# TensorE takes a step's products with V between the first head's transposes and the second head's scores

## The chip, the cores and the metric

The kernel runs on one core of one Trainium2 chip. The metric is device time in microseconds (us), the median of repeated runs.

## The reference

Attention with a cumulative decay, then two gated feed-forward layers, all float32. The change touches the attention alone.

```python
# q, k, v: (4, 8, 576, 64); s: (4, 8, 576)
scores = q @ k.T / sqrt(64)
cum = cumsum(maximum(s, 0), axis=-1)
scores = where(causal, -1e9, scores + minimum(-(cum[:, :, :, None] - cum[:, :, None, :]), 0))
scores = scores - max(scores)
attn = exp(scores); attn = attn / (sum(attn) + 1e-9)
x = (attn @ v)                       # reshaped to 2304 x 512
xn = x / rms(x) * g
x = (silu(xn @ w_gate) * (xn @ w_val)) @ w_out      # 512 -> 1536 -> 512
h = x @ w_in; out = (h - tanh(h)) @ w_out2          # 512 -> 2048 -> 512
```

## The kernel before

Attention goes over 4 batches of 20 steps; a step is one block of up to 128 queries (u = 0 to 4, with 1 to 5 blocks of keys) of a pair of heads. TensorE computes the scores of a step n into PSUM (SC), transposes the exponentials of step n-2 (PR into TP), and multiplies the transposed exponentials (PT) of step n-3 with V into OP. VectorE adds the mask and takes the extreme of the scores (`minima`), copies half of the transposed groups out of PSUM (`evacuate`), and scales OP into X (`output`), the latter for step n-4 at the end of its own step n. ScalarE takes the exponential, copies the other half of the groups and writes the reciprocal sums as a padding (`pad`), so that the transposes bring them along. With one group a head, the first head's group is ScalarE's and the second head's VectorE's. `values` waits for both copies of its step and for the `output` of two steps before its own. The feed-forward layers follow the attention, from about 232 us of the span on.

Of the kernel before, what the change touches and what calls it, by code (L numbers as in the profile page):

```python
# [36 lines left out]
T_LAG, V_LAG, O_LAG = 2, 3, 4  # L37
# [5 lines left out]
def q_block(u):  # L43

    start = 0 if u == 0 else PAD + P * (u - 1)
    size = PAD if u == 0 else P
    return start, size, start + size, u + 1
# [14 lines left out]
def groups_of(n, hh):  # L62

    turn, at = divmod(n, STEPS)
    return [(i + turn * NG, g) for i, (m, h, g) in enumerate(GROUPS) if (m, h) == (at, hh)]


def score_bank(u, hh):

    return 2 * hh if u == QB - 1 else 2 * (u % 2) + hh  # L70


def score_bank_free(n, hh):

    u = n % QB
    if u == 0:
        return 2 * n - 1
    if u == 1 or u == QB - 1 and hh == 0:
        return 2 * n - 2
    if u == QB - 1:  # L80
        return 2 * n
    return 2 * n - 3 + hh
# [41 lines left out]
def wait(eng, semaphore, count):  # L124

    if not isinstance(count, int) or count > 0:
        eng.wait_ge(semaphore, count)


def build(nc, qT, kT, v, s, w_up, w_down, g_col, out):  # L130
    ctx = ExitStack()
    with ctx:
# [854 lines left out]
        def _(pe):  # L987
# [3 lines left out]
            def scores(b, n, hh):  # L991

                p, u = n // QB, n % QB
                q0, z, nk, _ = q_block(u)
                j, k = p % 2, b * PAIRS + p
                if u == 0:
                    if hh == 0:
                        pe.wait_ge(decay_in[j], 16 * (2 * b + p // 2 + (4 if j == 0 else 1)))
                        wait(pe, qo_in[j], 16 * (2 * b + p // 2 + j))
                    if isinstance(b, int) and k == 0:  # L1000
                        for ready in (qo_first, klo_first, qlo_first):
                            pe.wait_ge(ready, hh + 1)
                    else:
                        pe.wait_ge(k_lo, 2 * k + hh - 1)
                        pe.wait_ge(q_lo, 2 * k + hh - 1)

                wait(pe, mins_done, b * 2 * STEPS + score_bank_free(n, hh))
                pe.nop(nofuse=True)
                bank, width = score_bank(u, hh), nk if nk <= BANK else nk // 2
                for i, a in enumerate(range(0, nk, width)):  # L1010
                    keys, sc = slice(a, a + width), SC[0:z, bank + i, 0:width]
                    pe.matmul(sc, QA[:, j, hh, q0:q0 + z], KA[:, j, hh, keys], start=True, stop=False)  # L1012
                    last = pe.matmul(sc, QO[0:D + 2, j, hh, q0:q0 + z], KD[0:D + 2, j, hh, keys],  # L1013
                                     start=False, stop=True)
                last.then_inc(scores_done, 1)

            def transposes(b, n, hh):
                _, z, _, _ = q_block(n % QB)
                pe.wait_ge(exp_done, b * 2 * STEPS + 2 * n + hh + 1)
                for g, ks in groups_of(n, hh):  # L1020

                    wait(pe, (evac_act, evac_dve)[g % 2], b * (NG // 2) + g // 2)
                    pe.nop(nofuse=True)
                    for i, j in reversed(list(enumerate(ks))):
                        if j == 0:
                            pe.wait_ge(pad_done, b * STEPS + n + 1)
                        last = pe.transpose(TP[:, g % 2, i * P:i * P + z],  # L1027
                                            PR[0:z, (b * STEPS + n) % 3, hh, j * P:(j + 1) * P], ident[0:z, 0:z])
                    last.then_inc(t_done, 1)

            def values(b, n):

                p, u = n // QB, n % QB
                z, nb = q_block(u)[1], q_block(u)[3]
                if u == 0:
                    pe.wait_ge(v_in[p % 2], 2 * 16 * (2 * b + p // 2 + 1))
                wait(pe, o_evac, b * STEPS + n - 1)
                done = groups_of(n, 1)[-1][0]
                pe.wait_ge(evac_act, b * (NG // 2) + done // 2 + 1)
                pe.wait_ge(evac_dve, b * (NG // 2) + (done + 1) // 2)  # L1040
                for j in range(nb):
                    for hh in range(2):
                        last = pe.matmul(OP[hh * D:(hh + 1) * D, n % 2, 0:z],  # L1043
                                  Vt[:, p % 2, j, hh * D:(hh + 1) * D],
                                  PT[:, (b * STEPS + n) % 3, hh, j * P:j * P + z], start=(j == 0), stop=(j == nb - 1))
                last.then_inc(pv_done, 1)

            def mean_square(c):
                pe.wait_ge(sq_sum, (c + 1) * (KT - 1))
                pe.matmul(MS, onesm[:], SQ[:, 0], start=True, stop=True).then_inc(ms_done, 1)  # L1050

            def batch(b, first=False, last=False):
                for n in range(STEPS):
                    scores(b, n, 0)
                    c = b - 1
                    if c in (0, 1) and n == MS_STEP[c]:
                        pe.wait_ge(o_evac, b * STEPS + n - V_LAG - 1)
                        mean_square(c)
                    if n >= T_LAG or not first:
                        transposes(b, n - T_LAG, 0)  # L1060
                    scores(b, n, 1)
                    if c in (0, 1) and n == MS_STEP[c]:
                        pe.wait_ge(ms_read, c + 1)
                    if n >= T_LAG or not first:
                        transposes(b, n - T_LAG, 1)
                    if n >= V_LAG or not first:
                        values(b, n - V_LAG)

            for b in range(B):
                batch(b, first=(b == 0), last=(b == B - 1))  # L1070
# [146 lines left out]
```

## Time and profile before

| | before |
|---|---|
| median of 3 runs | 1034.4 us (1034.01 to 1036.61) |
| profiled execution, its own time | 1032.04 us |
| its span | 1030.2 us |
| TensorE matmul busy | 997.0 us (97%) |
| VectorE busy | 755.7 us (73%) |
| ScalarE busy | 546.6 us (53%) |
| GpSimd busy | 577.5 us (56%) |
| granted TensorE clock, mean | 0.993 |

The profiled execution's time is what the runs measure; the span runs from its first to its last instruction. Matmuls are pipelined, and consecutive ones overlap in the records, so a busy TensorE is not one at its peak. The granted clock is given as a share of full speed.

### The profile page before, as it was taken

To read this page: it belongs to the slowest core of one execution; us is meant where nothing else is said; L and a number is where in the kernel's file an instruction comes from. 1 tells how busy PE (TensorE), PEld (TensorE's weight loads), DVE (VectorE), ACT (ScalarE), POOL (GpSimd) and SP (SyncE) were. 2 spreads that over 40 slices of the span, in tenths; PEclk is the share of its full clock that TensorE was granted. 3 is DMA by queue.
4 is the path that set the end of the run, shared out by engine and by line. 5 is a ranking of instruction groups with operands and counts; after the bars stand their busy time and mean duration, and the time that the engine had idled before them with its cause. 6 is when DMAs were issued, how large, how long until landed. Compare 5 with 4: busy or idle time off the path is not lost.

```text
span 1030.2 us, 18064 instructions
## 1 busy us (share of the span) xinstructions
PE 997.0 (97%) x6084; PEld 913.5 (89%) x6084; DVE 755.7 (73%) x1537; ACT 546.6 (53%) x1161; POOL 577.5 (56%) x560
## 2 busy tenths in 40 slices
PE   5999888999999999999999999999999999999998
PEld 4777666778999999999999999999889998899887
DVE  6888777887888768787767767688756977578543
ACT  5777676775554455543544435554444545455432
POOL 7985768892978018883058860299004980069300
PEclk9999989999999999999999999999999999999999
DMA  8443433411212212212122122112213222141122
GB/s 261 138 136 115 121 109 103 140 55 42 82 62 83 62 62 65 80 62 83 42 82 82 63 82 62 62 62 84 71 52 133 73 83 62 44 141 62 52 62 93
DMA packets 48099, 87.75 MB, mean 85 GB/s; under 512 B 5166, under 2 KB 14382, under 8 KB 48010
## 3 DMA queue, kind: packets, MB, share of 16 engines
q1 hardware_dynamic: 48010, 86.60, 26.6%
q8 instruction: 51, 0.84, 0.3%
q14 instruction: 38, 0.31, 0.1%
HBM read 77.28 MB, written 4.87 MB: 80 GB/s over the span
## 4 chain that ended last, share of the span: by engine, by line
PE 82%; DVE 2%; ACT 1%; issue 1%; POOL 0%; DVEq 0%; ACTq 0%
PE BK L1074 25%; PE BK L1076 25%; PE BK L1075 25%; PE OP L1043 2%; PE TP L1027 2%; PE SC L1012 1%; DVE PR L767 1%; ACT PR L531 1%; PE SC L1013 1%; DVE X L800 0%; DVE PT L789 0%; PE BK L1130 0%; DVE SQ L811 0%; POOL X L427 0%; ACT PR L551 0%
## 5 line engine op out<-in xcount | busy, mean ns | idle before, releaser
L1074 PE MATMUL BK<-XC,WU 128*128 128x384 f32 x840 | 281.7, 335 | 0.1
L1076 PE MATMUL BK<-XC,WU 128*128 128x384 f32 x840 | 280.7, 334 | 0.0
L1075 PE MATMUL BK<-XC,WU 128*128 128x384 f32 x840 | 280.6, 334 | 0.0
L397 POOL TENSOR_TENSOR ST<-ST 128x256 f32<-128x256 f32 x60 | 59.2, 986 | 296.2 <-DMA ST<-in_w_up 295.7
L858 DVE TENSOR_TENSOR WU<-ST,WU 128x512 fp32r<-128x512 f32 x177 | 173.8, 986 | 0.3 <-ACT WU L607 0.3
L1074 PEld LDWEIGHTS BK<-XC,WU 128*128 128x128 f32 x840 | 157.7, 188 | 1.2 <-issue 0.6
L1075 PEld LDWEIGHTS BK<-XC,WU 128*128 128x128 f32 x840 | 157.7, 188 | 0.3
L1076 PEld LDWEIGHTS BK<-XC,WU 128*128 128x128 f32 x840 | 157.7, 188 | 0.0
L663 ACT ACTIVATE WD<-WR 128x512 fp32r<-128x512 f32 x84 | 53.0, 631 | 168.7 <-PE BK L1076 168.7
L906 DVE TENSOR_TENSOR WD<-WR,WD 128x512 fp32r<-128x512 f32 x84 | 60.7, 722 | 105.2 <-ACT WD L663 105.2
L607 ACT ACTIVATE WU<-ST 128x512 fp32r<-128x512 f32 x177 | 116.8, 695 | 1.6 <-POOL ST L399 0.8
L1076 PE MATMUL BK<-WD,HS 128*128 128x512 f32 x288 | 112.1, 389 | 0.0
L1075 PE MATMUL BK<-WD,HS 128*128 128x512 f32 x288 | 112.1, 389 | 0.0
L1074 PE MATMUL BK<-WD,HS 128*128 128x512 f32 x288 | 112.0, 389 | 0.0
L876 DVE TENSOR_TENSOR U<-U,BK 128x384 f32<-128x384 f32 x120 | 66.1, 551 | 55.4 <-PE BK L1076 54.4
L1027 PE MATMUL TP<-ident,PR 128*128 128x128 f32 (+1 forms) x480 | 89.4, 288 | 15.3 <-issue 8.1
L767 DVE CUSTOM_DVE_ANT_0 PR<-SC,mask 64x64 f32<-64x64 f32 (+4 forms) x160 | 78.3, 489 | 28.5 <-PE SC L1013 26.3
L531 ACT ACTIVATE PR<-PR,NM 64x64 f32<-64x64 f32 (+4 forms) x160 | 89.2, 557 | 16.1 <-DVE NM L767 15.8
L1074 PE MATMUL BK<-HS,WD 128*128 128x384 f32 x288 | 96.2, 334 | 0.0
L1075 PE MATMUL BK<-HS,WD 128*128 128x384 f32 x288 | 96.2, 334 | 0.0
L1076 PE MATMUL BK<-HS,WD 128*128 128x384 f32 x288 | 96.2, 334 | 0.0
L1027 PEld LDWEIGHTS TP<-ident,PR 128*128 128x128 f32 (+1 forms) x480 | 58.7, 144 | 35.6 <-issue 19.6
(111 smaller groups left out, 1976.4 us busy)
## 6 DMA issues: line engine op xcount, KB each, us to landing
ST<-in_w_up SPq DMA_DIRECT2D x120, 256.0 KB, 2.9
WR<-in_w_down SPq DMA_DIRECT2D x84, 256.0 KB, 2.6
Kraw<-in_kT SPq DMA_DIRECT2D x16, 576.0 KB, 4.1
Qraw<-in_qT SPq DMA_DIRECT2D x16, 576.0 KB, 5.9
out_rows<-HF SPq DMA_DIRECT2D x18, 256.0 KB, 2.1
QO<-QA SPq DMA_DIRECT2D x15, 288.0 KB, 6.2
Vt<-in_v SPq DMA_DIRECT2D x16, 256.0 KB, 2.9
Vt<-in_v SPq DMA_DIRECT2D x16, 32.0 KB, 2.0
```

What stands on the lines that cost most here:

```text
L397: pool.tensor_tensor(raw[:, 3], raw[:, 6], raw[:, 5], ALU.add).then_inc(s_done, 1)
L531: act.activation(pr, pr, ACT.Exp, bias=NM[0:z, n % 4, hh:hh + 1], scale=-1.0, accum_out=RS[0:z, n % 4, hh, 0:1]).then_inc(exp_done, 1)
L607: act.activation(WU[u % 2][:, 0, cols], ST[:, u % 2, cols], ACT.Copy).then_inc(wu_hi, 1)
L663: act.activation(WD[:, d % 2, 0], WR[:, d % 2], ACT.Copy).then_inc(d_hi, 1)
L767: dve.tensor_tensor_reduce(PR[0:z, (b * STEPS + n) % 3, hh, PAD:PAD + nk].rearrange("p (a f) -> p a f", a=halves), sc, mask[0:z, end - nk: ...
L858: dve.tensor_tensor(WU[u % 2][:, 1, cols], ST[:, u % 2, cols], WU[u % 2][:, 0, cols].bitcast(F32), ALU.subtract).then_inc(wu_lo, 1)
L876: dve.tensor_tensor(out_[:, j], in_[:, j], BK[:, banks + bank, 0:CH], ALU.add).then_inc(comb, 1)
L906: dve.tensor_tensor(WD[:, d % 2, 1], WR[:, d % 2], WD[:, d % 2, 0].bitcast(F32), ALU.subtract).then_inc(d_lo, 1)
L1027: last = pe.transpose(TP[:, g % 2, i * P:i * P + z], PR[0:z, (b * STEPS + n) % 3, hh, j * P:(j + 1) * P], ident[0:z, 0:z])
L1074: pe.matmul(dst, w(0), x(0), start=start, stop=False, skip_group_check=skip_group_check)
L1075: pe.matmul(dst, w(0), x(1), start=False, stop=False, skip_group_check=skip_group_check)
L1076: return pe.matmul(dst, w(1), x(0), start=False, stop=stop, skip_group_check=skip_group_check)
```

## The change

In the order of TensorE's instructions, `values(b, n - V_LAG)` goes from behind the second head's transposes to between the first head's transposes and the second head's scores. What each piece waits for, and the other engines' programs, are as they were. The two steps that also hold a mean of squares keep their wait for `ms_read`, now ahead of all three.

```diff
                     if n >= T_LAG or not first:
                         transposes(b, n - T_LAG, 0)
-                    scores(b, n, 1)
                     if c in (0, 1) and n == MS_STEP[c]:
                         pe.wait_ge(ms_read, c + 1)
+                    if n >= V_LAG or not first:
+                        values(b, n - V_LAG)
+                    scores(b, n, 1)
                     if n >= T_LAG or not first:
                         transposes(b, n - T_LAG, 1)
-                    if n >= V_LAG or not first:
-                        values(b, n - V_LAG)
```

## Rows read from the trace of the kernel before

**Rows 1.** Timeline, one attention step: start us, us, engine, line, out<-in, count, idle before

```profile
214.27 0.42 PE L1012 MATMUL SC<-KA,QA 128*128 128x320 f32 x1
...
214.97 0.42 PE L1012 MATMUL SC<-KA,QA 128*128 128x320 f32 x1
...
215.66 1.31 PE L1043 MATMUL OP<-PT,Vt 128*64 128x128 f32 x20
...
215.76 0.49 DVE L767 CUSTOM_DVE_ANT_0 PR<-SC,mask 128x320 f32<-128x320 f32 x1
...
216.18 0.22 DVE L789 COPY PT<-TP 128x64 f32<-128x64 f32 x1
...
216.31 0.58 DVE L800 TENSOR_TENSOR X<-OP,PT 64x128 f32<-64x128 f32 x2
...
216.91 0.47 PE L1012 MATMUL SC<-KA,QA 128*128 128x448 f32 x1
```

**Rows 2.** Windows: stretch, its length, busy us per engine (count), granted clock, DMA, GB/s

```profile
129.00:155.00 26.00, 22.63 (x174) 17.33 (x174) 20.22 (x79) 19.02 (x56) 16.07 (x16) 0.87 0.38 113
```

## The prediction

> The attention, about the first 232 us, is bound by TensorE with VectorE close behind. In the step shown, TensorE goes from the first head's scores at 214.27 to the next step's at 216.91 almost without a pause, 2.64 us [rows 1].
>
> The change adds no work. It moves the products with V, 1.31 us in this step, ahead of the second head's scores, and so delays those scores, VectorE's pass over them, the second head's transposes and VectorE's copy of them. The products of the next step wait for that copy and for VectorE's output behind it. Before, those products stood at the end of the next step, and two steps of TensorE's work covered this chain; now it closes in each step: products with V, second scores, VectorE's pass, copy, output, next products.
>
> By the rows this loop is 1.31 us for the products, some 0.5 of the 0.69 us that scores and transposes take between 214.97 and 215.66, 0.2 of estimated hand-over, 0.42 from the pass to the copy (215.76 to 216.18), 0.71 to the output's end at 216.89, and 0.1 back to TensorE: 3.2 us against 2.64, so 0.6 us more [rows 1]. Steps with more keys have a longer pass and copy and few products, which before hid more of the chain; I take 0.7 us as the mean. Over 80 steps that is 56 us.
>
> TensorE then idles in every step. Where it paused before, its granted clock fell to 0.87 in the mean of 26 us [rows 2]; more of that lengthens the loop's TensorE part, and I add 12 us. The feed-forward layers don't change. The sum is 1034 + 56 + 12 = 1102 us.
>
> The strongest way to the other side: VectorE's pass over the first head's scores fills the time of the products, the two heads' work comes evenly spaced, and the loop's slack suffices, so that TensorE's present pauses shrink and the time is 1030 us.
>
> I predict 1102 us, with a range of 1060 to 1150 us; chances are 0.04 for faster, 0.04 for within 0.3%, and 0.92 for slower.

## The result, and the profile after

The changed kernel is slower by 3%.

| | before | after |
|---|---|---|
| median of 4 runs | 1034.2 us (1033.1 to 1036.6) | 1065.4 us (1062.5 to 1069.6) |
| ratio, 95% interval | | 1.0302 (1.0262 to 1.0341) |
| profiled execution, its own time | 1032.04 us | 1065.75 us |
| its span | 1030.2 us | 1063.9 us |
| TensorE matmul busy | 997.0 us | 1000.7 us |
| VectorE busy | 755.7 us | 766.5 us |
| granted TensorE clock, mean | 0.993 | 0.990 |

All of it lies in the attention. A group of products with V of 4 matmuls comes once in a block of five steps, so the 16 blocks can be timed by it. In the kernel before, the first of these groups starts at 18.02 us and the last at 231.23 (213.2 us between them); after, at 16.98 and 263.43 (246.5 us). The difference, 33.2 us, is practically that of the spans, 33.7 us.

The same step as in [rows 1], from the timeline of the kernel after (start us, us, engine, line, out<-in, count, idle before and what ended it):

```profile
230.19 1.31 PE L1043 MATMUL OP<-PT,Vt 128*64 128x128 f32 x20 [0.36 <-DVE X L800]
...
231.43 0.41 PE L1012 MATMUL SC<-KA,QA 128*128 128x320 f32 x1
...
232.17 0.49 DVE L767 CUSTOM_DVE_ANT_0 PR<-SC,mask 128x320 f32<-128x320 f32 x1 [1.23 <-PE SC L1013]
...
232.58 0.22 DVE L789 COPY PT<-TP 128x64 f32<-128x64 f32 x1
...
232.72 0.58 DVE L800 TENSOR_TENSOR X<-OP,PT 64x128 f32<-64x128 f32 x2
...
233.40 0.34 PE L1043 MATMUL OP<-PT,Vt 128*64 128x64 f32 x4 [0.38 <-DVE X L800]
...
236.04 0.66 PE L1043 MATMUL OP<-PT,Vt 128*64 128x128 f32 x8 [0.60 <-DVE X L800]
...
239.26 0.88 PE L1043 MATMUL OP<-PT,Vt 128*64 128x128 f32 x12 [0.92 <-DVE X L800]
...
242.14 1.09 PE L1043 MATMUL OP<-PT,Vt 128*64 128x128 f32 x16
...
245.20 1.31 PE L1043 MATMUL OP<-PT,Vt 128*64 128x128 f32 x20 [0.36 <-DVE X L800]
```

Read downwards: products at 230.19, second scores at 231.43, VectorE's pass at 232.17 after 1.23 us of waiting for them, its copy at 232.58, its output from 232.72 to 233.30, and TensorE's next products at 233.40, which had waited for the output. That is the closed loop, 3.21 us long, from one group of products to the next. The six lines of products time the five steps of a block: 3.21, 2.64, 3.22, 2.88 and 3.06 us, 15.01 us together.

The same groups in the kernel before, whose 20-matmul group at 215.66 is in [rows 1]:

```profile
205.50 0.34 PE L1043 MATMUL OP<-PT,Vt 128*64 128x64 f32 x4
...
207.71 0.66 PE L1043 MATMUL OP<-PT,Vt 128*64 128x128 f32 x8
...
210.18 0.88 PE L1043 MATMUL OP<-PT,Vt 128*64 128x128 f32 x12
...
213.25 1.09 PE L1043 MATMUL OP<-PT,Vt 128*64 128x128 f32 x16
...
218.37 0.34 PE L1043 MATMUL OP<-PT,Vt 128*64 128x64 f32 x4
```

None of them waited. From the 20-matmul group on, and in the same order as above, the steps took 2.71, 2.21, 2.47, 3.07 and 2.41 us, 12.87 together. The change costs 0.50, 0.43, 0.75, -0.19 and 0.65 us in them: 2.14 us a block. Only the sum compares equal work. Between two groups of products there stood both heads' scores and transposes of one step before, and the second head's of one step with the first head's of the next after; in the fourth interval that is ten transposes and scores of 192 keys twice before, nine transposes and scores of 64 and of 192 keys after.

Three blocks of each kernel, in the windows view (stretch, its length, busy us of TensorE's matmuls and weight loads, VectorE, ScalarE, GpSimd, with counts; granted clock, DMA share, GB/s). Before:

```profile
192.63:231.23 38.60, 37.18 (x343) 29.09 (x342) 31.93 (x141) 28.61 (x93) 36.80 (x33) 1.00 0.27 84
```

After:

```profile
218.40:263.43 45.03, 36.91 (x342) 28.90 (x343) 32.46 (x139) 29.72 (x93) 37.75 (x34) 1.00 0.25 72
```

The same three blocks' work, with every engine as busy as before within 1.2 us, takes 6.43 us longer. It is waiting, and not a slower clock: that is 1.00 in both. Who waited is in the view of the waits, here for 20 to 230 us (engine, line waited for, us in total, times, longest us). After:

```profile
PE OP L1043 <- DVE X L800: 21.4, 43, 0.9
...
DVE PR L767 <- PE SC L1013: 47.6, 55, 2.3
```

Before, the first of these didn't exist and the second was half as long:

```profile
DVE PR L767 <- PE SC L1013: 23.0, 34, 1.2
```

In the three blocks after alone (218.40 to 263.43), the pauses in front of the products add up to what these blocks take longer, 6.8 against 6.43 us, and come in four of the five steps:

```profile
PE OP L1043 <- DVE X L800: 6.8, 12, 0.9
```

Six blocks in the middle (7 to 12), where sums of squares and the norm come in as well, are longer in both kernels. That stretch, before:

```profile
97.22:115.04 17.82, 14.73 (x117) 11.42 (x117) 12.89 (x52) 12.65 (x34) 10.47 (x12) 0.90 0.37 101
...
132.94:148.73 15.79, 15.32 (x118) 11.63 (x117) 13.32 (x51) 10.18 (x34) 11.26 (x10) 0.84 0.34 107
```

and after, the blocks with the same work:

```profile
109.49:129.65 20.16, 14.89 (x117) 11.25 (x117) 12.25 (x49) 12.86 (x34) 10.46 (x12) 0.92 0.29 87
...
148.84:168.94 20.10, 17.53 (x118) 13.46 (x117) 13.39 (x52) 11.39 (x38) 11.21 (x10) 0.75 0.30 90
```

These answer to [rows 2]. The clock is lowered in both kernels there. The first pair differs by 2.34 us, hardly more than elsewhere, with a clock of 0.90 and 0.92; the second by 4.31 us, with a clock of 0.84 and 0.75; the other four pairs by 1.28 to 2.15 us. Over the six blocks the time went from 95.98 to 109.41 us, 2.24 us a block, against 2.14 elsewhere, and the granted clock, averaged over their lengths, from 0.93 to 0.91.

### The profile page after: what moved, and what is told of

Same layout as the page of the kernel before. It is cut to its first block, busy times and chain, and to the rows that moved or that the text cites. A ratio compares the mean times of both kernels' runs of the same rounds, so it can differ in the third digit from the quotient of the medians.

```text
span 1063.9 us, 18063 instructions
## 1 busy us (share of the span) xinstructions
PE 1000.7 (94%) x6084; PEld 915.6 (86%) x6084; DVE 766.5 (72%) x1537; ACT 550.8 (52%) x1161; POOL 573.4 (54%) x560
## 4 chain that ended last, share of the span: by engine, by line
PE 81%; DVE 3%; issue 1%; ACT 1%; POOL 0%; DVEq 0%; ACTq 0%
PE BK L1074 25%; PE BK L1076 25%; PE BK L1075 25%; PE OP L1043 3%; PE TP L1027 2%; PE SC L1012 1%; DVE X L800 1%; DVE PT L789 1%; PE SC L1013 1%; PE BK L1130 0%; DVE PR L767 0%; POOL X L427 0%; ACT PR L531 0%; DVE NM L767 0%; ACT L531 0%
## 5 line engine op out<-in xcount | busy, mean ns | idle before, releaser
L397 POOL TENSOR_TENSOR ST<-ST 128x256 f32<-128x256 f32 x60 | 61.8, 1030 | 300.4 <-DMA ST<-in_w_up 300.1
L858 DVE TENSOR_TENSOR WU<-ST,WU 128x512 fp32r<-128x512 f32 x177 | 182.5, 1036 | 0.0
L1043 PE MATMUL OP<-PT,Vt 128*64 128x128 f32 (+1 forms) x960 | 71.4, 286 | 28.1 <-DVE X L800 27.3
```

The costliest lines, as they stand in the source:

```text
L397: pool.tensor_tensor(raw[:, 3], raw[:, 6], raw[:, 5], ALU.add).then_inc(s_done, 1)
L858: dve.tensor_tensor(WU[u % 2][:, 1, cols], ST[:, u % 2, cols], WU[u % 2][:, 0, cols].bitcast(F32), ALU.subtract).then_inc(wu_lo, 1)
L1043: last = pe.matmul(OP[hh * D:(hh + 1) * D, n % 2, 0:z], Vt[:, p % 2, j, hh * D:(hh + 1) * D], PT[:, (b * STEPS + n) % 3, hh, j * P:j * P + ...
```

## The experiments

Two readings of every run are given: the median against the kernel before on the same chip, and "a block", the time of five steps at the undisturbed end of the attention in its profiled execution. The second repeats within about 0.02 us from block to block in nearly every kernel, and is the sharper one; the granted clock was 1.00 there in all of them but the one with the products first. Two theories: the loop (products, second scores, pass, copy, output, next products closes in one step), and its rival, that only the second head's scores come too late, which delays ScalarE's exponential and padding.

| change | median us | ratio (95%) | a block, us |
|---|---|---|---|
| before | 1034.2 | | 12.87 |
| the change | 1065.4 | 1.030 (1.026 to 1.034) | 15.01 |
| products first in the step | 1162.9 | 1.127 (1.120 to 1.133) | 21.0 to 21.2 (early, clock 0.84) |
| the change, output ahead of second pass | 1046.1 | 1.012 (1.009 to 1.015) | 13.75 |
| the change, products a step later | 1053.4 | 1.018 (1.016 to 1.021) | 13.33 |
| before, products a step later | 1041.1 | 1.006 (1.004 to 1.009) | 12.87 |
| products between second scores and second transposes | 1039.5 | 1.005 (1.003 to 1.006) | 13.11 |
| the change, products later and output ahead | 1047.1 | 1.012 (1.009 to 1.014) | 13.25 |
| before, output ahead of second pass | 1036.6 | 1.001 (1.000 to 1.002) | 13.13 |
| the change, a third output operation | 1079.7 | 1.042 (1.039 to 1.045) | 15.95 |
| second scores last | 1093.3 | 1.056 (1.051 to 1.060) | 16.38 |
| before, a third output operation | 1040.0 | 1.005 (1.003 to 1.007) | 13.39 |
| both scores together | 1033.9 | 0.999 (0.998 to 1.001) | 12.60 |
| both scores, products a step later, transposes | 1032.6 | 0.998 (0.996 to 1.000) | 12.09 |

**Products first in the step.**

```diff
                 for n in range(STEPS):
+                    c = b - 1
+                    squares = c in (0, 1) and n == MS_STEP[c]
+                    if not squares and (n >= V_LAG or not first):
+                        values(b, n - V_LAG)
                     scores(b, n, 0)
...
-                    if n >= V_LAG or not first:
+                    if squares and (n >= V_LAG or not first):
                         values(b, n - V_LAG)
```

> The products with V stand first in the step, ahead of the first head's scores, so directly behind the second head's transposes of the step before (except in the two steps with a mean of squares). Loop theory: they wait for VectorE's copy of just those transposes and for the output behind it, with none of TensorE's work left to hide the wait; the loop now holds both heads' scores and both transposes. Taking the pause from the trace after (copy and output, about 1.0 to 1.3 us a step), a block of five steps grows from 15.0 us to 18 to 20, the whole to 1110 to 1150 us. Rival theory (what costs is only that the second head's scores, and so its exponential and padding, come later, ScalarE's chain being the limit): the order round the step is the same as before, scores follow each other with the transposes between as before, so 1034 us and 12.9 us a block.

It took 1162.9 us, more than the loop theory's 1150, and the rival's 1034 is excluded. Two of its groups in the timeline:

```profile
71.60 0.88 PE L1043 MATMUL OP<-PT,Vt 128*64 128x128 f32 x12 [1.50 <-DVE X L800]
...
75.06 1.09 PE L1043 MATMUL OP<-PT,Vt 128*64 128x128 f32 x16 [1.28 <-DVE X L800]
```

Every group there waits for VectorE's output, 1.0 to 1.5 us, with none of TensorE's work in between to hide it. Round the step, TensorE's order is here that of the kernel before (scores, transposes, scores, transposes, products); only the products are those of one step further on. So what costs here is what the products wait for, and not the order round the step. The kernel also lost clock, which was not in the estimate, and how much of the time that took was not separated; the windows view of 26 to 97 us:

```profile
26.00:97.00 71.00, 52.05 (x366) 41.67 (x366) 33.09 (x145) 29.34 (x97) 40.02 (x42) 0.81 0.30 94
```

**The change, with VectorE's output ahead of its second pass.**

```diff
                 for n in range(STEPS):
...
                     for hh in range(2):
                         minima(b, n, hh)
...
-                    if n >= O_LAG or not first:
-                        output(b, n - O_LAG)
+                        if hh == 0 and (n >= O_LAG or not first):
+                            output(b, n - O_LAG)
```

> The changed kernel, with VectorE's output of step n-4 moved ahead of its pass over the second head's scores (it was at the end of VectorE's step). Loop theory: the output (about 0.55 us a step) leaves the loop, since the products then wait for the copy alone; a block of five steps falls from 15.0 us to the 12.9 that bound the kernel before, or a little above it, the whole to 1034 to 1045 us. Rival (late scores of the second head, ScalarE's chain): those scores are as late as in the changed kernel, and nothing is won: 1065 us.

13.75 us a block and 1046.1 us, both somewhat above what the loop theory gave. With the output out of the loop, 1.26 of the 2.14 us are gone, with the second scores no earlier than in the changed kernel: the rival alone can't be right. What is left is partly the copy, for which TensorE now waits:

```profile
221.11 0.88 PE L1043 MATMUL OP<-PT,Vt 128*64 128x128 f32 x12 [0.65 <-DVE PT L789]
```

and partly the edit itself, as its control shows below.

**The change, with the products one step later.** The end of the attention gets one more `values(B, -4)`, and the mean of squares keeps its wait.

```diff
-T_LAG, V_LAG, O_LAG = 2, 3, 4
+T_LAG, V_LAG, O_LAG = 2, 4, 4
```

> The changed kernel with the products with V one step later (step n-4 in place of n-3), at the same place in the step. Loop theory: copy and output that they wait for were done a whole step ago; no pause is left in front of them, a block takes 12.3 to 12.9 us and the whole 1025 to 1036 us. Rival (late scores of the second head, ScalarE's chain): unchanged at 1065 us.

A block takes 13.33 us, and no pause of TensorE in front of its products is left. That gives back 1.68 of the 2.14 us, and leaves both readings above the forecast, between the two theories. The remaining 0.46 was not expected: with nothing waiting for the output, the new order still costs something; the second scores, which come late in it, are the likely reason. VectorE's waits in it (20 to 230 us):

```profile
DVE PR L767 <- PE SC L1013: 38.8, 42, 3.7
```

TensorE's own waits in its three undisturbed blocks (217.26 to 257.30 us) are short, once a block each: for VectorE's pass to free a score buffer, for ScalarE's padding, and for VectorE's copy.

```profile
PE SC L1012 <- DVE NM L767: 0.8, 3, 0.3
PE TP L1027 <- ACT PR L551: 0.7, 3, 0.2
PE TP L1027 <- DVE PT L789: 0.6, 3, 0.2
```

That is 0.7 us a block, against 0.4 in the same blocks of the control that follows, and so shows part of the 0.46.

The median, 1053.4 us, is worse than the blocks say. The six middle blocks took 114.2 us in it against 95.98 before; in two of them the clock fell far:

```profile
106.89:127.79 20.90, 17.47 (x115) 13.70 (x115) 10.83 (x42) 11.96 (x33) 10.46 (x12) 0.67 0.27 74
168.23:189.34 21.11, 17.95 (x115) 13.62 (x114) 12.35 (x48) 12.76 (x35) 13.08 (x14) 0.68 0.27 83
```

Why this order pauses more there was not taken apart.

**Before, with the products one step later.** The same edit on the kernel before.

> The kernel before with the products with V one step later (step n-4), at the end of the step as before. Control for the run with both. Loop theory: the products did not wait before, so nothing is won: 1034 us, 12.9 us a block. If instead the later products bring something by themselves (more slack for output and copies), this run shows it alone.

12.87 us a block, exactly as before: the products waited for nothing. So the 0.46 us above belong to the order alone. The median rose by 6 us; in the profiled execution the six middle blocks took 100.1 us against 95.98, and the first block 16.2 against 14.3. So 1034 us, the forecast for the whole, was missed. VectorE's wait for scores, in the same window as above, is short here, but it waits for the products instead:

```profile
DVE X L800 <- PE OP L1043: 13.2, 27, 1.7
...
DVE PR L767 <- PE SC L1013: 7.0, 18, 2.0
```

So the wait for scores alone does not measure what the order costs. In three undisturbed blocks it is 5.7 us in the kernel before (12.87 us a block) and 5.6 us in the changed one with the products a step later (13.33 us).

**Products between the second scores and the second transposes.**

```diff
+                    scores(b, n, 1)
                     if n >= V_LAG or not first:
                         values(b, n - V_LAG)
-                    scores(b, n, 1)
                     if n >= T_LAG or not first:
                         transposes(b, n - T_LAG, 1)
```

> The products with V stand between the second head's scores and its transposes, so the scores are no longer behind them, but the transposes whose copy the next products need still are. Loop theory: the loop is products, second transposes, copy, output, next products, without the scores and VectorE's pass over them; summed over the five steps of a block from rows of the traces (products 4.4 us, transposes about 2.1, copies 2.3, outputs 2.8, hand-overs about 1.3) it is about 12.9 us, just at the 12.87 that the block took before: 12.9 to 13.3 us a block and 1034 to 1042 us. A rival by which any earlier place for the products costs in proportion to how far they move would give about half of the loss, 1050 us.

13.11 us a block and 1039.5 us, within both forecasts of the loop theory; the rival's 1050 us is excluded. Most of the loss comes from the scores that stand behind the products, not from the transposes.

**The change, with the products later and the output ahead.**

> The changed kernel with both: products one step later (n-4) and VectorE's output ahead of its pass over the second head's scores. With the later products alone a block took 13.33 us, 0.46 above the 12.87 of before, and no pause stood in front of the products. If that rest is VectorE (a pass that starts late because the second scores are late, then copy and output behind it, then the next pass that frees the score bank), moving the output into the time in which VectorE stands idle gives 12.4 to 12.9 us a block. If the rest is ScalarE's chain of exponential and padding, the block stays at 13.3 us. One caution: the output of a step then directly follows the products of the same step's turn, and may wait for them.

13.25 us, hardly under 13.33. By the forecast that would speak for ScalarE's chain, but in the undisturbed blocks TensorE waited only for VectorE's copy (1.5 us in three of them) and never for ScalarE. The caution came true instead: VectorE now waits for the products it scales (20 to 230 us), so the run decides nothing on the rest of 0.46 us.

```profile
DVE X L800 <- PE OP L1043: 20.9, 39, 2.0
```

**Before, with the output ahead.**

> The kernel before with VectorE's output ahead of its pass over the second head's scores, as a control for the same edit on the changed kernel. Loop theory: nothing waited for the output before, so moving it wins nothing; it fills no idle time either, as VectorE's idle time stood ahead of the pass over the first head's scores; it delays the second pass by some 0.6 us in the steps where VectorE has no slack: 12.9 to 13.4 us a block, 1034 to 1043 us.

13.13 us a block: the edit costs 0.26 us by itself, where it cuts no loop. On the changed kernel it won 1.26.

**The change, with a third output operation.**

```diff
                 dve.wait_ge(pv_done, step + 1)
+                dve.tensor_tensor(EX[:, n % 2, 0:z], OP[0:D, n % 2, 0:z], PT[0:D, step % 3, 0, 0:z], ALU.mult)
                 for hh in range(2):
```

> The changed kernel with a third operation in VectorE's output of every step (the first head's product once more, into a tile of its own that nothing reads; about 0.29 us). Loop theory: the output lies in the loop of each of the 80 steps, so the whole of it shows: 5 x 0.29 = 1.45 us a block, 16.4 to 16.5 us, and 80 x 0.29 = 23 us in all, 1085 to 1092 us. Rival (late second scores and ScalarE's chain): VectorE is idle for a quarter of the time and takes it in, under 8 us.

0.94 us a block more, and 14 us in all, not 1.45 and 23; the rival's 8 us at most is excluded. In its timeline the added operation is followed by the next after 0.20 us, though it is listed with 0.27:

```profile
247.89 0.27 DVE L799 TENSOR_TENSOR EX<-OP,PT 64x128 f32<-64x128 f32 x1
248.09 0.58 DVE L802 TENSOR_TENSOR X<-OP,PT 64x128 f32<-64x128 f32 x2
```

One step of the five has half as many queries, and the two starts are 0.14 us apart there (251.45 and 251.59). Four times 0.20 and once 0.14 are 0.94 us a block: all of what was added shows, on an engine that is idle for a quarter of the block. The Trainium skill, "VectorE: DVE Perf Modes", section "The DRAIN you can't avoid", has the next operation wait until the pipeline of the one in front is empty, but one that is not held back start earlier; the 0.20 beside 0.27 agrees.

**Before, with a third output operation.**

> The kernel before with the same third operation in VectorE's output of each step as was put into the changed kernel, where it cost 0.94 us a block of five steps, 0.19 a step (its place in VectorE's order is 0.20 us long in that trace). Loop theory: in the kernel before the output is in no loop of one step; it costs only where VectorE has no idle time, three steps of the five: about 0.6 us a block, 13.3 to 13.5 us, and 7 to 11 us in all, 1042 to 1046 us. If it costs 0.94 here as well, the extra operation doesn't tell the two kernels apart.

13.39 us a block, 0.52 more, and 5.8 us in all, a little less than forecast. The same operation costs a little over half as much where it is in no loop of one step.

**Second scores last.**

```diff
-                    scores(b, n, 1)
...
                     if n >= T_LAG or not first:
                         transposes(b, n - T_LAG, 1)
                     if n >= V_LAG or not first:
                         values(b, n - V_LAG)
+                    scores(b, n, 1)
```

> First scores, first transposes, second transposes, products with V, second scores: against the kernel before only the second head's scores move, behind the products. Loop theory: the products now follow the copy of the step before only because VectorE's pass over the second scores stands ahead of that copy in its program: products, second scores, pass, copy, output, next products close a loop of one step again, the same parts as in the changed kernel, 15.0 us a block (14.6 to 15.6) and about 1065 us. Rival (it is the place of the products ahead of the second transposes that counts, a pause between transposes and the copy of them): the transposes now come early, and the block returns to about 12.9 us, 1035 us.

16.38 us a block, 1093.3 us. The products stay where they were before and only the second scores go behind them, and it is worse than the change itself: what costs is work behind the products on which VectorE's copy waits. The size was missed, 16.38 against 15.0: TensorE now pauses at the second transposes, whose buffer is free only after the copy behind the late pass, which adds them to the loop. The view gives no releaser for this pause, but the transposes start 0.10 us after the copy's end at 260.41:

```profile
259.86 0.55 DVE L789 COPY PT<-TP 128x384 f32<-128x384 f32 x1
...
260.51 0.63 PE L1027 MATMUL TP<-ident,PR 128*128 128x128 f32 x4 [0.67 <-issue]
```

The products themselves hardly wait for the output here (2.1 us in all between 20 and 230 us, against 21.4 in the changed kernel): the round closes over the copy and the transposes.

**Both scores together; the products at the end as before.**

```diff
                     scores(b, n, 0)
...
+                    scores(b, n, 1)
                     if n >= T_LAG or not first:
                         transposes(b, n - T_LAG, 0)
-                    scores(b, n, 1)
```

> The kernel before with the second head's scores directly behind the first head's, so earlier, ahead of the first transposes; products at the end as before. Loop theory: nothing is behind the products that was not before; VectorE gets its second pass no sooner than it can take it; 12.6 to 12.9 us a block and 1028 to 1036 us. If the second scores' time is what counts in general, this way round should win in proportion: under 1025 us.

12.60 us a block, 0.27 less than before, and 1033.9 us, no measurable difference. Both are as the loop theory gave them; the time under 1025 us, which the place of the second scores alone would have given, did not come.

**Both scores, the products a step later, both transposes.** Against the changed kernel, besides `V_LAG` of 4 and what goes with it:

```diff
-                    if n >= T_LAG or not first:
-                        transposes(b, n - T_LAG, 0)
+                    scores(b, n, 1)
...
                     if n >= V_LAG or not first:
                         values(b, n - V_LAG)
-                    scores(b, n, 1)
+                    if n >= T_LAG or not first:
+                        transposes(b, n - T_LAG, 0)
```

> Both heads' scores, then the products with V one step later (n-4), then both transposes. The products wait for nothing recent, no scores stand behind them, and VectorE has both passes to work on during the products; only the transposes, whose copies have no product close behind, come later. Loop theory: no loop of one step holds the products; 12.3 to 12.9 us a block, 1025 to 1036 us, the candidate to beat both. If what costs is any work of the second head behind the products, 13.3 us or more.

12.09 us a block, 0.78 less than before and the shortest of all. Over the whole, 1032.6 us, 0.2% under the kernel before (0.9960 to 0.9995): its first timed block took 18.38 us against 14.28, and the six middle ones 98.9 us against 95.98, which takes back what the others save.

Not tried: more than two buffers for the products, which would take away the wait for the output alone. All eight PSUM banks are in use (four for scores, two for transposes, two for products), so a third buffer would share a bank with one that another engine may be using. By the Trainium skill, "PSUM — Partial Sum Buffer", section "PSUM bank collisions raise a hardware error ⚠️", two engines on one bank in the same 32 partitions at the same time raise an error; no run here shows it.

## Why the time rose, and why by half of the forecast

**The main cause: the products with V were moved ahead of work that their own successors wait for, and this closed a loop of one step between TensorE and VectorE.** The products of one step are followed by the second head's scores; VectorE passes over these, only then copies the transposes out of PSUM and scales the last products; and the next step's products wait for copy and scaling. In the changed kernel this round takes 3.21 us in the step whose products cover five blocks of keys, and five steps took 15.01 us in place of 12.87. In fifteen undisturbed steps the pauses of TensorE in front of the products add up to 6.8 us, where there were none before, and these steps took 6.43 us longer. With the products put one step later, so that nothing recent is awaited, five steps took 13.33 us; with VectorE's scaling moved out of the round, 13.75; with the products ahead of the second transposes but behind the second scores, 13.11. With no hiding work left in the round at all (products first in the step) they took about 21 us, at a granted clock of 0.84 against 1.00 elsewhere. The forecast had this mechanism, and the direction, right.

**A second, smaller part the forecast did not have.** Of the 2.14 us that five steps took longer, 0.46 stayed when the wait was gone: with the products a step later five steps took 13.33 us in the new order and 12.87 in the old. These two kernels differ in the order alone, so it is the order that costs this. That it works through the second scores, which come late, leave VectorE idle before its second pass and crowd it afterwards, is likely but not shown: between 20 and 230 us VectorE waited 38.8 us for scores in the first kernel and 7.0 in the second, but 13.2 us for products in the second, and in the undisturbed steps it waited as long for scores in the kernel before as in the first of these. The reverse helps a little: with both heads' scores together and early, five steps took 12.60 us, though the whole did not gain (1033.9 us). TensorE waited 0.7 us in five steps in the first of these kernels, for a score buffer, for ScalarE's padding and for VectorE's copy, and 0.4 us in the second; which of these comes first, and where the rest of the 0.46 lies, is not shown.

**The loop in the step read closely was right.** Forecast from the rows of before: 3.2 us, and 0.6 us more than then. Measured: 3.21 us, and 0.50 more. The terms fit one by one, so this was hardly luck: 1.24 us from the products to the second scores (1.31 forecast), 0.74 from there to VectorE's pass (0.7, part of it an estimate), 0.41 to the copy (0.42), 0.72 to the output's end (0.71) and 0.10 back (0.1). The small difference in the cost is in what it was compared with: 2.64 us from scores to scores, where the products themselves stood 2.71 us apart.

**The step that failed: 0.7 us as the mean over 80 steps, 56 us.** The forecast took the 0.6 us of the step it had read and raised it, because steps with more keys have a longer pass and copy; it did not sum the other four kinds of step. The five kinds cost 0.50, 0.43, 0.75, -0.19 and 0.65 us, a mean of 0.43, and 80 x 0.43 is 34 us; the spans differ by 33.7 and the medians by 31.2. The two kinds with more keys in their second scores than the step read (448 and 576 against 320) cost 0.43 and 0.75 us, a mean of 0.59, so nothing was to be raised; the two with fewer (64 and 192), which the forecast left out, cost -0.19 and 0.65, a mean of 0.23. The furthest off was an interval that the kernel before already took 3.07 us for, longer than the 2.88 that it took afterwards. But it no longer held quite the same work (nine transposes in place of ten, and fewer scores), so the five numbers are firm only in their sum. A loop costs only what its length exceeds the step's old time by, and that old time has to be read for each kind of step.

**The 12 us for a lower clock did not come.** This was the second term too large. Where the attention runs undisturbed the granted clock was 1.00 in both kernels, though TensorE now paused in most steps. In the middle thirty steps, where sums of squares and the norm come in, it was lowered in both, 0.93 on average before and 0.91 after, and five steps grew by 2.24 us there, only 0.1 more than elsewhere: 0.6 us in all for the clock and whatever else differs there.

**The way to the other side** (evenly spaced scores fill the pauses, 1030 us) fails on the same numbers: VectorE's wait for scores doubled, 23.0 to 47.6 us between 20 and 230 us, and TensorE's pauses grew rather than shrank.

**How firm the loop is.** A third operation in VectorE's scaling, which put its successor off by 0.20 us in four steps of five and by 0.14 in the fifth, cost 0.94 us in five steps of the changed kernel, all that was added, though VectorE is idle for a quarter of that time; in the kernel before it cost 0.52. With only the second scores put last, and the products where they were, five steps took 16.38 us, so it is not the products' own place that matters but what stands behind them. And with the old order round the step, but each time the products of one step further on, the kernel took 1162.9 us: there the wait makes the time, not the order.

What stays open: why the later products cost 6 us more in the old order, all of it in the first steps and the middle thirty, and why what is saved elsewhere is lost again there. The order that was best in the undisturbed part (both scores, products a step later, transposes; 12.09 us for five steps) won only 0.2% over the whole.

## What to carry to other kernels

When a piece of work on one engine is moved earlier, follow what was behind it: if that feeds a second engine whose in-order program ends in what the moved piece waits for, the loop may now close in one step where it had two. Sum the loop and compare it with the present length of each kind of step, one by one; a step that already takes longer costs nothing. A piece that has to move earlier can sometimes be given work from one step further back. That took away all of its pauses here, and 1.68 of the 2.14 us that five steps had lost, but not the whole loss: 1053.4 us against 1034.2 before.

## What the runs showed of the hardware that was not expected

Regular short pauses did not lower TensorE's clock here: in the changed kernel it paused up to 0.92 us at a time in most steps and was granted 1.00 over 71 us (26 to 97 us). Pauses of 1.0 to 1.5 us in every step, with the products first, went with 0.81 over the same 71 us; TensorE had less work in that time as well, and the runs do not tell the two apart. And an operation added to VectorE cost the 0.20 us to its successor's start and not the 0.27 us that its row lists: 0.94 us in five steps, where the listed times would give 1.3.
